# A reordering in three engines' instruction rows of an expert loop: weight high parts one group later, flags and a low part earlier

## The edit

Four orders change, and no operation is added or taken away. ScalarE takes the high parts of quarters 0 to 3 behind groups 6, 7, 9 and 10 instead of 5, 6, 8 and 9. VectorE writes the flags of the last search round (`is_full`) ahead of `rest_of(3)` instead of behind it. The second half of the proposals, `propose_rest`, is cut in two: its first two operations, now `weigh_rest`, stand ahead of `multiply(10)`, the other three behind it; and `low(k + 1, 1)` stands ahead of both instead of behind.

```diff
--- before.py
+++ after.py
@@ -677,7 +677,7 @@
 ST = TILES // SC
 SPLIT_EARLY = {1: 2, 2: 3}
 WO_EARLY = 4
-SPLIT_AT = {5: 0, 6: 1, 8: 2, 9: 3}
+SPLIT_AT = {6: 0, 7: 1, 9: 2, 10: 3}
 AHEAD = 5
 NG = 3
 GJ = TILES // NG
@@ -1202,9 +1202,12 @@
             step(dve.tensor_tensor(lm[:, :, :], logit[:, :, :], tb(pen[:, :]), ALU.add))
             highest(lm)
 
-        def propose_rest(at_first=False):
+        def weigh_rest(at_first=False):
+
             step(dve.tensor_tensor(weight[:, :, :], first[:, :, :], tb(tie8[:, :]) if at_first else tiefree[:, :, :], ALU.mult))
             step(dve.tensor_reduce(wmax[:, :], weight[:, :, :], AX.X, ALU.max))
+
+        def propose_rest(at_first=False):
             step(dve.tensor_scalar(wmax[:, :], wmax[:, :], 0.5, None, ALU.max))
             step(dve.tensor_tensor(prop[:, :, :], weight[:, :, :], eb(wmax[:, :]), ALU.is_equal))
             if at_first:
@@ -1380,6 +1383,7 @@
 
 
         highest(logit)
+        weigh_rest(True)
         propose_rest(True)
         keys()
         start = ct.n
@@ -1404,6 +1408,7 @@
         propose()
         for t in range(1, T):
             low(0, t, acc[t])
+        weigh_rest()
         propose_rest()
         keys()
         per = ct.n - start + ROUNDS
@@ -1492,8 +1497,8 @@
                 narrow(p, 9)
                 tally(p, 10)
                 multiply(3)
+                is_full(p, 10)
                 rest_of(3)
-                is_full(p, 10)
                 narrow(p, 10)
                 give()
                 multiply(4)
@@ -1544,10 +1549,12 @@
             if beside == "search":
                 propose()
             rest_of(9)
+            low(k + 1, 1)
+            if beside == "search":
+                weigh_rest()
+            multiply(10)
             if beside == "search":
                 propose_rest()
-            low(k + 1, 1)
-            multiply(10)
             low_parts(k + 1, 2)
             rest_of(10)
             low(k + 1, 2)
```

## What the kernel has to compute

```python
def _moe_ref(x, w_gate, w1, w2):           # x 3072x320, w1 8x320x1024, w2 8x1024x320
    logits = x @ w_gate
    order = np.argsort(-logits.flatten())  # greedy: best pair first, cap = N // E
    ...
    for e in range(E):
        mask = assigned == e
        out[mask] = np.maximum(x[mask] @ w1[e], 0.0) @ w2[e]

def _moe2_ref(x, w_a, w_b, w_out):         # w_a, w_b 320x1536, w_out 1536x320
    return ((x @ w_a) * (x @ w_b)) @ w_out
```

## The kernel as it stood

| | |
|---|---|
| time, median of 3 runs | 877.52 us (877.22 to 879.18) |
| the profiled execution | 874.91 us, span 873.2 us |
| TensorE matmuls busy | 784.0 us (90%) |
| VectorE busy | 600.9 us (69%) |
| ScalarE busy | 287.4 us (33%) |
| GpSimd busy | 147.9 us (17%) |
| mean granted TensorE clock | 0.963 |
| chain that ended last, by engine | PE 49%, DVE 17%, DMA 5%, ACT 4% |

### One profiled run, no edit

How to read it: one execution, slowest core, us unless ns; L and a number is a source line. 1 busy time by engine, 2 the same in 40 slices (tenths; PEclk the granted TensorE clock), 3 DMA queues, 4 the chain that set the end, 5 groups by cost and what they waited for, 6 DMA issues and landing times.

```text
span 873.2 us, 16474 instructions
## 1 busy us (share of the span) xinstructions
PE 784.0 (90%) x5794; PEld 728.6 (83%) x5794; DVE 600.9 (69%) x1776; ACT 287.4 (33%) x522; POOL 147.9 (17%) x186
## 2 busy tenths in 40 slices
PE   0999999533899999999999999999999999999995
PEld 0899999422788988988898888988888999999994
DVE  7688898888777866876677677767766783464321
ACT  4334443402333422342234225223422342342221
POOL 6656666101000110110011001100110101011001
PEclk9999999755999999999999999999999999999998
DMA  3867778106002300320040013002200220220000
GB/s 110 238 208 209 211 213 284 52 0 199 25 23 68 90 24 1 105 60 15 0 148 30 0 43 112 23 0 66 89 23 0 81 74 25 65 89 24 1 2 23
DMA packets 51624, 66.63 MB, mean 76 GB/s; under 512 B 6376, under 2 KB 42232, under 8 KB 51576
## 3 DMA queue, kind: packets, MB, share of 16 engines
q1 hardware_dynamic: 37352, 50.31, 19.2%
q10 hardware_dynamic: 11856, 7.87, 3.1%
q0 software_dynamic: 2368, 7.88, 2.7%
HBM read 57.88 MB, written 8.16 MB: 76 GB/s over the span
## 4 chain that ended last, share of the span: by engine, by line
PE 49%; DVE 17%; DMA 5%; ACT 4%; issue 3%; SPq 2%; POOL 1%; DVEq 0%; ACTq 0%
PE acc L893 17%; PE psB L893 16%; PE psA L893 14%; DMA w_raw<-in_w_dram 4%; DVE ab L1430 3%; ACT a_sb L1166 2%; DVE cmp L1190 1%; DVE ab_lo L1435 1%; ACT w_hi L1096 1%; DVE w_lo L1352 1%; DVE at_slot L1328 1%; PE psT L985 1%; DVE w_lo L1348 1%; PE psT L1004 1%; SPq L841 1%
## 5 line engine op out<-in xcount | busy, mean ns | idle before, releaser
L893 PE MATMUL psA<-x_hi,wa 128*128 128x384 f32 x480 | 135.7, 345 | 0.0
L893 PE MATMUL psB<-x_hi,wb 128*128 128x384 f32 x480 | 134.6, 342 | 0.0
L1430 DVE TENSOR_TENSOR ab<-a_sb,psB 128x384 f32<-128x384 f32 x96 | 53.1, 553 | 84.0 <-ACT a_sb L1166 82.9
L1166 ACT COPY a_sb<-psA 128x384 f32<-128x384 f32 x96 | 45.9, 478 | 170.2 <-PE psB L893 170.2
L893 PE MATMUL psA<-x_lo,wa 128*128 128x384 f32 x288 | 99.2, 344 | 0.0
L861 POOL DMA_INDIRECT xg<-xs_dram,idx_g x24 | 24.8, 1032 | 437.9 <-DVE idx_g L1342 433.0
L893 PE MATMUL psB<-x_lo,wb 128*128 128x384 f32 x288 | 97.6, 339 | 0.0
L893 PE MATMUL acc<-wo_hi,ab_hi 128*128 128x320 f32 x288 | 91.5, 318 | 5.0 <-DVE ab_lo L1435 4.9
L893 PE MATMUL acc<-wo_lo,ab_hi 128*128 128x320 f32 x288 | 90.4, 314 | 0.0
L893 PE MATMUL acc<-wo_hi,ab_lo 128*128 128x320 f32 x288 | 89.4, 310 | 0.0
L893 PEld LDWEIGHTS psB<-x_hi,wb 128*128 128x128 f32 x480 | 86.8, 188 | 1.0
(11 more groups left out here) (260 smaller groups left out, 1733.7 us busy)
## 6 DMA issues: line engine op xcount, KB each, us to landing
w_raw<-in_w_dram SPq DMA_DIRECT2D x32, 320.0 KB, 3.6
w_raw<-in_w_dram SPq DMA_DIRECT2D x32, 256.0 KB, 3.2
toks<-in_tok_dram SPq DMA_DIRECT2D x24, 324.0 KB, 3.6
qks<-in_qk_dram SPq DMA_DIRECT2D x48, 160.0 KB
w_raw<-in_w_dram SPq DMA_DIRECT2D x64, 64.0 KB, 3.2
gate<-in_tok_dram SPq DMA_DIRECT2D x6, 640.0 KB, 5.5
xs_dram<-y ACTq DMA_DIRECT2D x24, 160.0 KB, 3.6
qst<-in_qk_dram ACTq DMA_DIRECT2D x48, 60.0 KB
```

Of the source, the lines that this page charges most:

```text
L893: last = pe.matmul(ps, w, x, start=start, stop=stop)
L1166: act.copy(a_sb[g % 2][:, :], psA[g % 2][:, 0:CAP]).then_inc(sm["a_copied"], 1)
L1430: dve.tensor_tensor(ab[g % 2][:, :], a_sb[g % 2][:, :], psB[g % 2][:, 0:CAP], ALU.mult).then_inc(sm["ab_done"], 1)
```

## Timing with the edit

Change in run time: -0.56%.

The changed kernel takes 872.28 us (median of 9 runs, 868.81 to 874.92) against 877.51 us (9 runs, 873.3 to 879.18): ratio 0.9944, 95% interval 0.9923 to 0.9965, that is 3 to 7 us faster. Forecast were 869.5 us and a range of 865.5 to 874.8.

A forecast was written before the change was run, and what follows sets the result against it. TensorE was taken to bound the six search turns, with 2.0 us of waits each to win and 0.4 to 0.8 us given back; net 1.35 us a turn, 8 us in all, gave 869.5 us, between 865.5 and 874.8.

The forecast's parts named there:

- TensorE bounds the turn, so only its waits are to be had: Six search turns of about 82 us: TensorE is busy for all but some 2 us, which can be had.
- the four waits, 2.0 us a turn, go: TensorE's waits go: turned tile's low part 0.8 us, at_slot 0.5, gated product's low part 0.4, flags 0.3.
- the widening copy holds up the second high part and costs 0.4 to 0.8 us a turn: Gather-held copy delays the second high part, so low_parts(k+1, 1), multiply(8), rest_of(8) come late for project(8): 0.4 to 0.8 us back.
- strongest way to a slower kernel: High parts of quarters 2, 3 behind tiles 9, 10: project(10), first up products wait over 2.3 us a turn; about 880 us.
- net 1.35 us a turn: Each search turn: waits removed less the 0.4 to 0.8 us given back leave a gain of 1.35 us.
- six turns, and nothing for the turn with no search: Six search turns gain 8 us; the turn with no search has neither ScalarE stall and counts nothing.
- the low part moved ahead of five operations takes away the wait of 0.75 us: Moved ahead of five VectorE operations (about 1.6 us), it ends before TensorE turns the next tile; the 0.8 us goes.

## Afterwards

### Why the prediction was right, and what it mis-sized

**Outcome and main cause.** 8 us less were forecast (877.5 to 869.5 us), 3 to 7 us less measured (ratio 0.9944). The main cause is that up to four waits of TensorE a turn went, which the orders of ScalarE's and VectorE's rows had made, and a turn fell from 82.31 to 80.99 us. Before, ScalarE stood about 2 us, twice a turn (1.91 and 2.03 us in the turn read), at high-part copies whose weights had not landed, and the copies of gate tiles 6 and 9 behind them came late, though TensorE had long ended those tiles. One group later ScalarE no longer stands: the one-line move of `SPLIT_AT` alone, in the kernel before, gave a ratio of 0.9943 and turns of 81.33 us. But VectorE's moves alone, with ScalarE's order as before, also gave 81.33 us a turn (ratio 0.9926, interval 0.9892 to 0.9961). Either half brings 0.98 of the 1.32 us, and neither can be called the greater one.

**Step: TensorE bounds the turn, so only its waits are to be had.** Right. All busy times stayed within 2 us; what moved were waits.

**Step: the four waits, 2.0 us a turn, go.** Right in kind, too small in size. TensorE's small matmuls, counted from `mine`, date the same point in both traces. These are, in the turn whose `mine` starts at 433.69 us, the third `slots` (the matmuls on `at_slot`) and the three turned tiles of the kernel before:

```profile
445.40 0.30 PE L1019 MATMUL psT<-where,at_slot 128*128 128x6 bf16 x6 [0.86 <-DVE at_slot L1328]
453.40 0.49 PE L885 MATMUL psT<-identf,xg 128*128 128x128 f32 x3
457.87 0.49 PE L885 MATMUL psT<-identf,xg 128*128 128x128 f32 x3
464.02 0.52 PE L885 MATMUL psT<-identf,xg 128*128 128x128 f32 x3 [0.75 <-DVE x_lo L1378]
```

and of the changed one, `mine` at 435.41 us:

```profile
446.07 0.31 PE L1019 MATMUL psT<-where,at_slot 128*128 128x6 bf16 x6
454.07 0.49 PE L885 MATMUL psT<-identf,xg 128*128 128x128 f32 x3
459.76 0.49 PE L885 MATMUL psT<-identf,xg 128*128 128x128 f32 x3
464.19 0.49 PE L885 MATMUL psT<-identf,xg 128*128 128x128 f32 x3
```

From one point to the next the two kernels part as follows:

| stretch of the turn | what changed there | us gained |
|---|---|---|
| to the third `slots` | wait for `at_slot`, idle 0.86 us before | 1.05 |
| first to second turned tile | new wait before `project(8)`, idle 1.00 us | -1.22 |
| second to third turned tile | waits before `project(9)` (0.49 us) and for the turned tile (0.75 us) gone | 1.72 |
| to the first count of the next search | new wait before `project(10)` (0.35 us); one of 0.14 us gone | -0.26 |
| to the flags of the last round | flags ahead of `rest_of(3)` | 0.44 |

So some 3.2 us were won in that turn (one of the longer ones before, 82.5 us) and 1.5 us given back. The forecast took the waits of one turn, and they differ from turn to turn: the wait for `at_slot` was 0.86 us in this turn and 0.5 us in the next. As a mean that was well chosen all the same: over the six turns the four kinds of wait were 12.8 us of idle time (4.9 us less the 1.0 us of the last turn, 4.5, 2.3 and 2.1 us), 2.1 us a turn. What made it small is that it counted idle time, while a wait costs TensorE about 0.2 us more, and these are three or four waits a turn.

**Step: the widening copy holds up the second high part and costs 0.4 to 0.8 us a turn.** Right in mechanism, too small: in the turn dated 1.0 us of idle time before `project(8)`, 1.22 us in instants. With the high parts taken ahead of the widening copy in group 7 the wait went, the turn fell from 80.99 to 79.72 us and the kernel to 863.42 us. That is the most that the change left lying. The wait before `project(10)`, 0.35 us idle, the forecast named only in its strongest way to a slower kernel (late low parts of quarters 2 and 3, more than 2.3 us a turn). It is there, but small.

**Step: net 1.35 us a turn.** Measured 1.32 us. Two terms were too small, one on each side, and the agreement is in part luck.

**Step: six turns, and nothing for the turn with no search.** This is the term that was mis-sized. In the five turns between the second and the seventh `mine` the change won 6.6 us; from there to the end, which holds the last groups of the sixth turn and the whole seventh and eighth, it won nothing (192.74 and 192.85 us). The forecast said that the seventh turn, which has no search, has neither of ScalarE's stalls. It has one of them, in the kernel before,

```profile
779.18 0.83 ACT L1095 CAST w_hi<-w_raw 128x768 fp32r<-128x768 f32 x1 [1.89 <-DMA w_raw<-in_w_dram]
```

but little of it reaches TensorE. `project(10)` starts 0.13 us behind the end of the matmul ahead of it, and with no gap in the changed kernel, which by the instants is worth 0.4 us:

```profile
787.16 0.34 PE L893 MATMUL psB<-x_lo,wb 128*128 128x384 f32 x1
787.63 0.41 PE L893 MATMUL acc<-wo_hi,ab_hi 128*128 128x320 f32 x1
```

The seventh turn also runs the widening copies, and so takes the new wait of the changed kernel:

```profile
776.31 0.41 PE L893 MATMUL acc<-wo_hi,ab_hi 128*128 128x320 f32 x1 [0.89 <-DVE ab_lo L1440]
```

Dated by the same small matmuls it cost 1.2 us, against 0.5 us that the sixth turn's end had won and the 0.4 us before `project(10)` of the seventh. So that turn lost where nothing was counted. With the high parts ahead of the widening copy that last stretch took 190.49 us.

**Step: the low part moved ahead of five operations takes away the wait of 0.75 us.** The wait went (the five were put at about 1.6 us; from 461.55 to 463.32 us in the trace before, they hold VectorE for 1.8 us), but beside ScalarE's new order the move was not needed. With that order changed and this operation left in place the wait was gone too; that this is because `rest_of(9)` then ends sooner against TensorE is argued, not tested. VectorE's moves alone took the same wait away. So the two halves overlap, and they give 0.98 us a turn each when alone and 1.32 us together; whether this one wait is the whole of the overlap of 0.64 us was not traced.

**Open.** The interval of the ratio, 0.35 to 0.77%, holds the 6 us or so that these turns give, and its middle is 1 to 2 us lower. The two profiled executions are only 2.5 us apart in their spans. The first turn took 0.2 us more in the changed kernel's profile, with a wait of 1.28 us for a count that the kernel before does not show there. The part ahead of the experts, in which no instruction changed, ended 3.8 us later in that profile, 2.4 us of it at a wait for a transfer (0.9 us before, 3.3 us after; 1.4 to 4.1 us in three other variants of the kernel). Neither was followed up, and with one profile of each kernel neither can be called an effect of the change. The flags' move was not run by itself; its size rests on the dated stretch (0.44 us) and on the 0.34 us a turn between ScalarE's new order alone and the whole change.

The Trainium skill, "TensorE: Matmul & The Clock Gate", section "Architectural detail: the array is 16× 32×32, not 1× 128×128", says that the queues of ScalarE and VectorE are strict first-in first-out. By that rule no copy starts ahead of a waiting one; the trace agrees, with the gate tile's copy at 458.87 us taken right behind high parts that had waited 2.03 us in the kernel before, and the one at 453.51 us right behind those that had stood behind the widening copy's 1.52 us in the changed one. "Perfetto Trace Analysis" (the Trainium skill, Optimization Strategy) advises looking for the gaps on the bounding engine and what blocks them. That led to the right instruction each time; the idle time shown there was about 0.2 us less than what a gap cost here.

### What to carry to other kernels

In an engine that runs in order, put an operation that waits for a transfer behind those that are ready by then, and when you move it, look which other transfer it now stands behind: moving one group on took away two stalls of some 2 us and put the same work behind a gather, and turning those two round then brought another 1.27 us a turn, nearly as much as the whole change (1.32 us). Two repairs that advance the same chain overlap, so measure each alone before you credit it. Carry every new wait also into the turns that have none of the old ones.

### What the runs showed of the hardware

A wait costs TensorE more than its idle time. With 0.86 us of idle time before the third `slots` that point came 1.05 us later, and with 1.00 us before `project(8)` the next dated point 1.22 us later. The first matmul behind the second of these gaps took 0.41 us, and 0.34 us where there was no gap, and the next one started 0.26 us behind it instead of 0.17 us.

The same weight transfers landed at different instants against the search in one execution: in the kernel before, ScalarE's idle time for them ran from 0.64 to 2.55 us. Turns of one kernel differed by 1.7 us (80.75 to 82.42 us) where VectorE's moves were made and ScalarE waited for the weights. In the kernel before, where it waited too, they differed by only 0.8 us (82.00 to 82.76 us), and in the kernels that did not wait by 0.35 us (79.61 to 79.96 us, with the high parts first) to 0.8 us. So the landings alone do not set the spread.
